# Reordering the mask transfers and GpSimd's work within the attention slots of an attention and two-MoE kernel

**Profiler page.** The page is one execution under the profiler, slowest core; times in us unless marked ns, Lnnn a source line. Parts: engine busy times, 40 slices in busy tenths (PEclk is TensorE's granted clock), DMA queues, the critical chain, the costliest instruction groups (busy, mean ns, idle before and its releaser), DMA issues.

```text
span 973.7 us, 15539 instructions
## 1 busy us (share of the span) xinstructions
PE 964.7 (99%) x5332; PEld 901.4 (93%) x5332; DVE 591.4 (61%) x930; ACT 458.3 (47%) x844; POOL 356.5 (37%) x346
## 2 busy tenths in 40 slices
PE   8999999999999999999999999999999999999998
PEld 6889999999999999999998989989889899898997
DVE  5779888888977771769553453544635436355442
ACT  4368888888875552555440431503314134042230
POOL 1212564676745310335270340613405125042130
PEclk9999999999999999999999999999999999999999
DMA  9445776764435420301110201102011020100102
GB/s 228 123 110 123 186 179 186 193 162 104 98 109 186 124 76 1 114 1 45 44 44 1 65 23 43 44 0 67 22 43 38 5 65 22 43 23 22 44 25 106
DMA packets 93603, 76.40 MB, mean 78 GB/s; under 512 B 34288, under 2 KB 79344, under 8 KB 93552
## 3 DMA queue, kind: packets, MB, share of 16 engines
q1 hardware_dynamic: 93552, 75.73, 28.1%
HBM read 54.56 MB, written 7.39 MB: 64 GB/s over the span
## 4 chain that ended last, share of the span: by engine, by line
PE 92%; SPq 2%; DMA 2%; issue 1%; POOL 1%; DVE 1%; ACT 0%; POOLq 0%
PE ps L344 25%; PE ps L346 25%; PE ps L345 25%; PE ps L1617 5%; PE ps L1603 3%; PE ps L1606 3%; PE ps L1632 3%; PE ps L1634 3%; PE ps L1583 1%; PE ps L1567 1%; DMA w_more<-in_moe_w 1%; SPq L393 1%; DMA k_main<-mask 1%; DVE expo L1156 1%; PE ps L1573 0%
## 5 line engine op out<-in xcount | busy, mean ns | idle before, releaser
L752 POOL TENSOR_TENSOR v_sum<-kept,kept 128x384 f32<-128x384 f32 x48 | 49.4, 1030 | 350.5 <-ACT kept L914 350.4
L914 ACT COPY kept<-ps 128x384 f32<-128x384 f32 x144 | 68.6, 479 | 212.6 <-PE ps L346 211.7
L1470 DVE SCALAR_TENSOR_TENSOR acc<-ps,gate,acc 128x512 f32<-128x512 f32 (+1 forms) x97 | 72.2, 744 | 139.7 <-PE ps L346 139.7
L345 PE MATMUL ps<-v_lo,hid_hi 128*128 128x512 f32 (+1 forms) x388 | 150.2, 387 | 0.0
L344 PE MATMUL ps<-v_hi,hid_hi 128*128 128x512 f32 (+1 forms) x388 | 150.2, 387 | 0.0
L346 PE MATMUL ps<-v_hi,hid_lo 128*128 128x512 f32 (+1 forms) x388 | 150.1, 387 | 0.0
L1156 DVE TENSOR_SCALAR_CACHE_REDUCE expo<-ps 128x768 f32<-128x768 f32 x96 | 91.8, 956 | 25.5 <-PE ps L1606 25.3
L1318 DVE TENSOR_TENSOR u_sum<-ps,kept 128x384 f32<-128x384 f32 x48 | 26.7, 557 | 121.5 <-PE ps L346 121.5
L1170 DVE TENSOR_TENSOR pT_lo<-ps,pT_hi 128x768 fp32r<-128x768 f32 x96 | 91.5, 953 | 6.7 <-ACT pT_hi L859 6.0
L845 ACT ACTIVATE expo<-expo,neg_max 128x768 f32<-128x768 f32 x96 | 90.3, 941 | 4.2 <-DVE expo L1156 4.2
L859 ACT CAST pT_hi<-ps 128x768 fp32r<-128x768 f32 x96 | 76.6, 798 | 23.0 <-PE ps L1617 22.7
(11 more groups left out here) (169 smaller groups left out, 2346.2 us busy)
## 6 DMA issues: line engine op xcount, KB each, us to landing
w_raw<-gate_sums SPq DMA_DIRECT2D x16, 512.0 KB, 3.6
e_raw<-in_moe_w SPq DMA_DIRECT2D x64, 128.0 KB, 2.3
v_raw<-in_moe_w SPq DMA_DIRECT2D x32, 256.0 KB, 3.3
w_raw<-in_moe_w SPq DMA_DIRECT2D x48, 128.0 KB, 3.6
made_raw<-in_moe_w SPq DMA_DIRECT2D x16, 256.0 KB, 4.2
gate_sums<-made SPq DMA_DIRECT2D x8, 512.0 KB, 3.6
raw_qk<-in_q SPq DMA_DIRECT2D x16, 192.0 KB, 3.2
raw_qk<-in_k SPq DMA_DIRECT2D x16, 192.0 KB, 3.9
```

The lines of the kernel that those rows point to most:

```text
L345: nc.tensor.matmul(out_ps, lhs_hi, rhs_lo, start=False, stop=False, skip_group_check=onto)
L752: nc.gpsimd.tensor_tensor(v_sum[:, :], kept[s][1][:, :], kept[s][2][:, :], ALU.add).then_inc(v_done, 1)
L914: nc.scalar.copy(kept[s][n][:, :], ps[4 * s + n][:, 0:HALF]).then_inc(kept_done, 1)
L1470: nc.vector.scalar_tensor_tensor(acc[:, t, cols], down_bank(h, t, n)[:, cols], gate_f[:, bass.ds(t * E + e, 1)], acc[:, t, cols], ALU.mult ...
```

**Old kernel.**

| | before |
|---|---|
| median of 3 runs, us | 974.2 (974.09 to 974.21) |
| the profiled execution, us | 975.53 |
| span of its profile, us | 973.7 |
| TensorE busy, us (share of the span) | 964.7 (99%) |
| VectorE busy | 591.4 (61%) |
| ScalarE busy | 458.3 (47%) |
| GpSimd busy | 356.5 (37%) |
| chain that ended last | TensorE 92%, SyncE's queue 2%, DMA 2%, GpSimd 1%, VectorE 1%, issue 1% |
| granted TensorE clock | 1.00 |

**Task.**

```python
mask = q_bucket[:, :, :, None] == k_bucket[:, :, None, :]      # 6 sign bits of q @ proj, k @ proj
scores = np.where(mask, scale * q @ k.T, -1e9)                 # batch 2, 8 heads, 768 positions, head_dim 64
x = softmax(scores) @ v                                        # -> (1536, 512)
a = x @ w1; b = x @ w2                                         # first layer, 512 -> 1024
x = ((a * b) @ w3) @ w_out                                     # 1024 -> 1024 -> 512
p = domain_probs / (domain_probs.sum(-1, keepdims=True) + 1e-9)
for e in range(4):                                             # second layer
    out += p[:, e:e + 1] * (np.maximum(x @ w1[e], 0.0) @ w2[e])
```

**Patch.** On SyncE the masks of a head move at the end of the slot that made them, not behind the next slot's first load; the weights of the sums are loaded right behind the store of the sums before them, and the store stands ahead of `move_q`; the loop over the making pairs is unrolled. On GpSimd a slot now begins with the sums, then the scalings, then the gate parts, and the splits of q, k and v come last. The last pair keeps its order.

```diff
             def attention(i, first, last, making=False):
 
                 for s in range(2):
-                    if making:
-                        load_made(i - 1, s)
-                    if s or not first:
-                        move_masks(2 * i + s + 1, 1 - s)
                     if s or not first:
                         spread_reciprocals(2 * i + s - 1, i + (s - 1) // 2, 1 - s, first)
                     load_v(i + 1, s, False)
                     move_k(2 * i + 2 + s, s)
                     if not last:
                         load_qk(i + 2, s, False)
-                    move_q(2 * i + 2 + s, i + 1, s)
                     if making:
                         store_made(i - 1, s)
+                        if i - 1 + s < FG:
+                            load_made(i - 1 + s, 1 - s)
+                    move_q(2 * i + 2 + s, i + 1, s)
                     store_reciprocals(2 * i + s)
+                    move_masks(2 * i + 2 + s, s)
 
             for s in range(2):
                 move_k(s, s)
...
 
             sp.wait_ge(wp_mm, FK)
             sp.sem_inc(made_stored, 1)
-            with sp.Fori(1, FG + 1) as i:
+            load_made(0, 0)
+            for i in range(1, FG + 1):
                 attention(i, False, False, True)
             for i in range(FG + 1, PAIRS - 2):
                 attention(i, False, False)
             attention(PAIRS - 2, False, True)
-            move_masks(HEADS - 1, 1)
             spread_reciprocals(HEADS - 3, PAIRS - 2, 1, False)
 
 
...
             def attention(i, first, last, parts=(), making=False):
                 for s in range(2):
                     m = 2 * i + s
-                    if last and s == 0:
-                        for n in parts:
-                            first_parts(n)
+                    if making:
+                        make_sums(2 * (i - 1) + s)
+                    if s == 0 and not first and not last:
+                        x_scale(i - 1, 0)
+                        x_scale(i - 1, 1)
+                    for n in parts[s] if parts else ():
+                        first_parts(n)
                     if not last:
                         split_qk(m + 2, s)
                     if s == 0:
                         split_v(m + 1, i, 1, first)
                     elif not last:
                         split_v(m + 1, i + 1, 0, False)
-                    if making:
-                        make_sums(2 * (i - 1) + s)
-                    if s == 0 and not first:
+                    if s == 0 and last:
                         x_scale(i - 1, 0)
                         x_scale(i - 1, 1)
-                    if parts and not last:
-                        for n in parts[s]:
-                            first_parts(n)
 
             def combine(w, done, g):
 
...
             attention(DK, False, False, ((), (-1,)), True)
             attention(DK + 1, False, False, ((0,), (1, 2)))
             attention(DK + 2, False, False, ((3,), (4, 5)))
-            attention(PAIRS - 1, False, True, (6, 7))
+            attention(PAIRS - 1, False, True, ((6, 7), ()))
 
             pool.wait_ge(score_mm, TILES * (HEADS - 1))
             pool.wait_ge(w_loaded[0], 64)
```

**Forecast.** The prediction took TensorE to bound the kernel in the 16 heads of attention. Losses of 19.6 us less 2.6 us of mask waits gave +17 us, so 991 us, range 982 to 997.

**After the run.** Slower: a run takes 4.1% more time than it did.

The changed kernel took 1014.4 us (median; 1012.7 to 1017.2) against 974.2 us before: 1.041 times as long, with a 95% interval of 1.039 to 1.043, some 40 us. The prediction had 991 us, 982 to 997.

The account below looks back on a forecast made before the run.

Parts of the forecast that it names:

- 19.6 forecast: Even slots, pairs 1 to 6: projection slips of 5.8 (pair 1), 4.5 (pairs 2 to 4), 5.1 (pair 5), 4.2 us (pair 6).
- The step that failed: Even slots of pairs 2 to 4: second scaling waits for VectorE's half, delaying q_main's split; about 1.5 us each, 4.5 us together.
- pair 1: Even slot: first weights requested after the masks' four issues, then 3.1 us sums, 2.4 us scaling; projection slips about 5.8 us.
- pair 5: Even slot: the first gate part, two operations and 1.8 us, also comes ahead of the split; 5.1 us lost.
- pair 6: Even slot: a gate part of a cast and a subtraction, 2.7 us, also comes ahead of the split; 4.2 us lost.
- The gain: Attention on TensorE: moving mask transfers and sums earlier should take away most of 2.6 us of mask waits.

**Why the prediction was wrong.**

The forecast, 974.2 us to some 991 us, had the direction and the place right: GpSimd's split of q, moved behind other work on its in-order queue, comes too late for the projection on TensorE. The size was wrong by more than half: the kernel took 1014.4 us. Of the 23 us beyond the forecast some 10 are longer waits (TensorE waited 29.6 us for the split, against 19.6 forecast; 7.5 of the 10 lie in the even slots of pairs 2 to 4, 2.9 in an odd slot), and some 13 are TensorE's busy time, which no term covered.

**Main cause of the outcome.** GpSimd's scalings of the finished rows of x (`x_scale`) now stand ahead of the splits in the even slots of pairs 1 to 6. Put first alone in the old kernel they cost 28.8 us (1004.1 against 975.3 us); put back alone in the changed kernel they give 27 of its 40 us back (987.7 us). Sums of weights put first are the second part: with them put back too the time fell from 987.7 to 976.1 us, 1.2% of the kernel before (its ratio went from 1.014 to 1.002).

**The step that failed.** The prediction let one thing end the scaling's wait, VectorE's second half of the head before, with the first scaling done by then, and put 1.5 us on each even slot of pairs 2 to 4. That chain is real: in the old kernel with scalings first and the spread of reciprocals left out, the scalings wait for VectorE and TensorE waits 1.6 us a slot. But `x_scale` has two waits in its code, and in these slots the later one is the spread, which holds back both scalings. It has a store ahead of it that must land first: in pair 3 the reciprocals' store to DRAM was issued at 157.75 and landed 5.06 us later, and only then was the spread issued, which took 3.56 us more. The slots of pairs 2 to 4 lost 4.2, 4.1 and 3.7 us instead of 1.5. In the old kernel with scalings first, leaving the spread out is worth 15.4 us (1004.1 against 988.7).

In the changed kernel the spread is not alone in this. The sums of weights that stand ahead of the scalings ended only 0.9 to 1.3 us before the spread let these begin, and later than VectorE's half (in pair 3, 165.39 and 165.09 against 166.66). Without the spread they would have held both scalings nearly as long there; no run leaves the spread out of the changed kernel.

In the trace of before, the spread shows no wait in the attention slots, since the scalings came late enough to find the reciprocals there. But its issue in pair 3 and its median time to landing were to be seen, and were left out (a row of the timeline, then one of the DMA issues: KB each, us from issue to landing):

```profile
153.31 0.56 SPq L388 DMA_DIRECT2D rec_rows<-sum_reciprocals  x1
...
rec_rows<-sum_reciprocals SPq DMA_DIRECT2D x16, 192.0 KB, 3.5
```

By these the spread lands at about 156.8, 2.0 us behind VectorE's half (154.80). With both scalings (2.40 us) and the split (0.82 us) behind it, the projection would start at about 160.0 instead of 155.77: 4.3 us lost by this estimate, close to the 4.2, 4.1 and 3.7 us measured.

The chain that ended last, after the change, shows that path in pair 3 in order of time (start us, us, what):

```profile
157.07 0.64 SPq L393
157.75 5.06 DMA sum_reciprocals<-row_rec
162.83 3.56 DMA rec_rows<-sum_reciprocals
167.20 0.59 issue
167.80 1.18 POOL x_raw L633
168.98 0.78 POOL q_main L610
169.80 1.50 PE ps L1581 x4
```

The two DMA pieces make 8.6 us of the 12 us before the projection starts. The Trainium skill, page "DMA: Bandwidth & Descriptors", section "Anatomy of one DMA — SWDGE (gpsimd) path", puts the fixed cost of a transfer on that path down mostly to the receipt that its last byte has landed, and names HBM targets as the heaviest. That path is GpSimd's; on SyncE's queue here the store of 3 KB took about as long as the spreads of 192 KB (medians 3.7 and 3.4 us), which is in line with a cost that does not go by size, though no run separates that from a queue busy with other transfers.

**The odd slot of pair 4.** The prediction gave odd slots no loss. There the sums, whose weights landed late, and two gate parts of 1.8 us precede the split, and TensorE waited 2.9 us.

**The clock.** No term stood for it. Behind six of the seven waits the granted clock was at or near its lower level for some 4 us, and TensorE's busy time grew by 13.1 us (six times some 4 us at half the rate would be 12 us, an estimate). With the waits filled by matmuls on zeros the clock stayed up but for two stretches; TensorE's own busy time fell by 7.5 us and the kernel's time by only 4, as TensorE then waited longer for splits that came hardly earlier. So busy time lost to the clock does not add to the waits in full; what all of the 13.1 us are worth stays open. The Trainium skill, page "TensorE: Matmul & The Clock Gate", section "What's actually happening", has the array at half clock after idleness. The trace agrees where the granted clock was 0.50 behind a wait of 5.3 us; behind another, of 2.90 us, it stayed at 1.00.

**What held.** The three terms worked out slot by slot: pair 1, where the first weights are asked for behind the masks (4.97 us, 5.8 predicted), pair 5 (5.3, 5.1 predicted) and pair 6 (4.3, 4.2 predicted). In pair 5 the first scaling began on the spread, but the second could not have begun much earlier, as VectorE's half ended at 236.54:

```profile
235.47 2.47 POOL L633 TENSOR_TENSOR x_raw<-x_raw,rec_rows 128x384 f32<-128x384 f32 x2 [9.53 <-DMA rec_rows<-sum_reciprocals]
...
235.99 0.55 DVE L1176 TENSOR_TENSOR x_raw<-ps,o_low 64x384 f32 x1
```

So the spread cost some 0.2 us there at most. In pair 6 the second scaling waited for VectorE, as reckoned. The gain came too: all 2.6 us of waits for masks went. It is not shown to come from moving the masks: with that order kept, but scalings and sums back behind the splits, 3.2 us of them are there.

**What to carry to other kernels.**

Before work is moved ahead in an in-order queue, list every wait that it has in the code and the latest time at which each is met in the trace; a wait that never showed in the profile may only have been hidden by the old place. Loads that the program issues a slot earlier may still land too late for the work put first, if they stand behind the store and the moves of that slot: the weights for pair 3's even slot were issued from 155.52, and GpSimd idled until 162.35 for them. When TensorE's waits lower its clock, test by filling the waits before adding the slower work to the bill.

**What the runs showed of the hardware that was not expected.**

The lower clock did not follow the length of a wait alone: behind 2.90 us it stayed at 1.00, behind 1.74 us it fell once and behind 1.75 us it did not. With 3.3 us of fill ahead of the wait it fell behind 2.20 us and stayed at 1.00 behind 1.94 us. A store of 3 KB followed by a 192 KB spread of it took 5.06 + 3.56 = 8.6 us from issue to landing, more than half of a 14.2 us slot.
